# Windowed attention ahead of a mixture of experts: a 64-row score product, a third V buffer, paced weight loads and a later zero fill

**Trace summary.** How to read it: one execution, slowest core, us unless ns; L and a number is a source line. 1 busy time by engine, 2 the same in 40 slices (tenths; PEclk the granted TensorE clock), 3 DMA queues, 4 the chain that set the end, 5 groups by cost and what they waited for, 6 DMA issues and landing times.

```text
span 1182.0 us, 19543 instructions
## 1 busy us (share of the span) xinstructions
PE 1127.5 (95%) x6316; PEld 994.6 (84%) x6317; DVE 412.2 (35%) x703; ACT 293.3 (25%) x675; POOL 484.0 (41%) x334
## 2 busy tenths in 40 slices
PE   7999439999999999999999999999999999999998
PEld 6999427888888888888888888999999999999997
DVE  6677452222222222222222234332332423323322
ACT  5777402111111121121111112221121221211211
POOL 5893054168975749392968328610010010100000
PEclk9999759999999999999999999999999999999999
DMA  8999338647642424242433322220020020200000
GB/s 254 298 314 278 67 108 271 205 157 258 197 133 81 141 79 134 71 150 66 141 122 124 98 80 80 89 61 21 1 80 0 10 70 0 80 0 0 27 1 27
DMA packets 62637, 129.26 MB, mean 109 GB/s; under 512 B 12784, under 2 KB 20976, under 8 KB 62608
## 3 DMA queue, kind: packets, MB, share of 16 engines
q0 software_dynamic: 18128, 64.42, 18.4%
q1 hardware_dynamic: 32240, 42.17, 10.9%
q10 hardware_dynamic: 12240, 22.29, 5.6%
HBM read 94.21 MB, written 34.64 MB: 109 GB/s over the span
## 4 chain that ended last, share of the span: by engine, by line
PE 91%; DMA 3%; SPq 2%; DVE 2%; issue 1%; ACT 1%; POOL 1%; ACTq 0%; DVEq 0%; POOLq 0%
PE bank L485 14%; PE bank L487 14%; PE bank L486 14%; PE bank L592 4%; PE bank L594 4%; PE bank L593 4%; PE wide L592 4%; PE wide L594 4%; PE wide L593 4%; PE wide L539 3%; PE wide L610 3%; PE wide L612 3%; PE wide L611 3%; PE bank L421 2%; PE wide L447 2%; PE bank L502 2%
## 5 line engine op out<-in xcount | busy, mean ns | idle before, releaser
L1012 POOL TENSOR_TENSOR wts<-stage,cfs 128x1024 fp32r<-128x1024 f32 x82 | 156.0, 1902 | 141.5 <-PE bank L487 132.1
L1014 POOL TENSOR_TENSOR wts<-stage,wts 128x1024 fp32r<-128x1024 f32 x82 | 196.8, 2400 | 6.4
L784 DVE TENSOR_TENSOR hid<-wide,hid 128x512 fp32r<-128x512 f32 x86 | 59.5, 692 | 266.9 <-ACT hid L916 266.9
L485 PE MATMUL bank<-wts,xin 128*128 x344 | 140.8, 409 | 2.9 <-DVE xin L778 2.9
L485 PE MATMUL bank<-wts,hid 128*128 x344 | 139.5, 406 | 0.4 <-issue 0.4
L916 ACT CAST hid<-wide 128x512 fp32r<-128x512 f32 x86 | 50.5, 587 | 348.9 <-PE wide L539 324.2
L487 PE MATMUL bank<-wts,xin 128*128 x344 | 136.9, 398 | 0.0
L486 PE MATMUL bank<-wts,xin 128*128 x344 | 136.8, 398 | 0.0
L487 PE MATMUL bank<-wts,hid 128*128 x344 | 135.8, 395 | 0.0
L486 PE MATMUL bank<-wts,hid 128*128 x344 | 135.8, 395 | 0.0
L1100 POOL DMA_INDIRECT rest<-ysort,posi x36 | 34.3, 953 | 247.7 <-PE bank L575 237.9
(11 more groups left out here) (125 smaller groups left out, 1925.8 us busy)
## 6 DMA issues: line engine op xcount, KB each, us to landing
stage<-wexp POOLq DMA_DIRECT2D x64, 512.0 KB, 4.1
xsort<-rest SPq DMA_DIRECT2D x43, 256.0 KB, 3.2
ysort<-rest ACTq DMA_DIRECT2D x43, 256.0 KB, 2.0
rest<-xsort ACTq DMA_DIRECT2D x42, 256.0 KB, 2.7
stage<-wffn POOLq DMA_DIRECT2D x18, 512.0 KB, 3.9
arena<-vt SPq DMA_DIRECT2D x24, 260.0 KB, 4.7
arena<-kt SPq DMA_DIRECT2D x24, 256.0 KB, 4.1
arena<-qt SPq DMA_DIRECT2D x48, 96.0 KB, 4.5
```

Of the source, the lines that this page charges most:

```text
L485: pe.matmul(dst, lhs[:, 0, c, :], w_hi_at, start=first, stop=False)
L784: nc.vector.tensor_tensor(hT[:, 1, cs, :], wide[0][:, half, :].rearrange("p (c i) -> p c i", c=4), hT[:, 0, cs, :].bitcast(F32), ALU.subtr ...
L1012: nc.gpsimd.tensor_tensor(hi, stage[u][:], cvec(K_ONE, 1).to_broadcast([P, CH]), ALU.mult).then_inc(w_hi, 1)
L1014: nc.gpsimd.tensor_tensor(lo, stage[u][:], hi.bitcast(F32), ALU.subtract).then_inc(w_lo, 1)
```

**Old kernel.**

- time, median of 3 runs: 1184.28 us (1184.15 to 1184.87)
- the profiled execution, its own time: 1183.78 us
- its span in the profile: 1182.0 us
- busy: PE, PEld, DVE, ACT, POOL: 1127.5, 994.6, 412.2, 293.3, 484.0 us
- attention, first to last score product: 8 to 122 us
- routing: about 135 to 165 us
- experts and feed-forward: from 165 us on

**Reference program.**

```python
# attention: B, H, S, D = 4, 8, 576, 64
scores = scale * np.matmul(q, k.transpose(0, 1, 3, 2))
scores = np.where(masks, scores, -1e9)       # window 32; heads 4..7: dilation 4
scores = scores - np.max(scores, axis=-1, keepdims=True)
attn = np.exp(scores)
attn = attn / (np.sum(attn, axis=-1, keepdims=True) + 1e-09)
x = np.matmul(attn, v)                       # -> 2304 x 512
# experts: E, F = 8, 1024
noisy = x @ w_gate + np.log1p(np.exp(x @ w_noise)) * noise
top2 = np.argpartition(-noisy, 2, axis=1)[:, :2]
# for each of the two experts of a token, weighted by a softmax over the two:
out[mask] += top2_w[mask, k, None] * (np.maximum(x[mask] @ w1[e], 0.0) @ w2[e])
# feed-forward: 512 -> 1536 -> 512
g = x @ w_gate
y = (g * (1.0 / (1.0 + np.exp(-g))) * (x @ w_val)) @ w_out
```

**Modification.**

- The score product contracts over the 64 rows of one head, and takes the two heads of a pair in turn, rows 0 to 63 and rows 64 to 127, each into its own bank. Q is loaded once, in one transfer, with no zero half. The product of a tile waits until both halves of the last one are masked.
- x of tile t-2 is turned between the two halves of the probabilities. ScalarE takes both halves of the exponentials in a row and then copies the logits, with one instruction for two.
- V has three buffers, and its load is issued two tiles ahead.
- The first loads are reordered: K and Q of tile 0, then the masks, then K and Q of tile 1.
- The loads of expert weights are held back: chunk n (below 16) waits for the scores of about tile 3n/2 - 2.
- The zero rows of ysort are written in one transfer behind the loads of the logits: 7 tiles of 128 rows, where 9 stores were spread over attention.

```diff
+VB = 3
...
-        q_sb = [part(HEADS * QT).rearrange("p (s a i) -> p s a i", s=2, a=PAIRS) for _ in range(2)]
+        q_sb = [part(PAIRS * QT).rearrange("p (a i) -> p a i", a=PAIRS) for _ in range(2)]
...
-        v_sb = [part(HEADS * VW).rearrange("p (h d) -> p h d", h=HEADS) for _ in range(2)]
+        v_sb = [part(HEADS * VW).rearrange("p (h d) -> p h d", h=HEADS) for _ in range(VB)]
...
             def load_q(t, u):
-                for s in range(2):
-                    rows = slice(HEAD * s, HEAD * (s + 1))
-                    sp.dma_start(q_sb[u][rows, s], qt[bass.ds(t, 1), rows].rearrange("o p (a i) -> p (o a) i", a=PAIRS)).then_inc(qk_in[u], 16)
+                sp.dma_start(q_sb[u], qt[bass.ds(t, 1)].rearrange("o p (a i) -> p (o a) i", a=PAIRS)).then_inc(qk_in[u], 16)
...
+            load_k(0, 0)
+            load_q(0, 0)
             sp.dma_start(masks, cm).then_inc(mask_in, 16)
-            load_k(0, 0)
-            sp.wait_ge(q_zero, 1)
-            load_q(0, 0)
+            load_k(1, 1)
+            load_q(1, 1)
             sp.dma_start(cfs[:], cf).then_inc(const_in, 16)
+            load_v(0, 0)
             sp.dma_start(wgate[:], wgn).then_inc(const_in, 16)
-            load_v(0, 0)
+            load_v(1, 1)
             sp.dma_start(cbf[:], cb).then_inc(r_const, 16)
-            load_k(1, 1)
-            sp.wait_ge(q_zero, 2)
-            load_q(1, 1)
...
             def step(j, u, j3, c):
...
-                if not isinstance(t, int) and u == 0:
-                    sp.wait_ge(z_made, 1)
-                    sp.dma_start(ysort[bass.ds((j + (MT + 1 - TILES // 2)) * P, P), :], zeros).then_inc(z_out, 16)
...
-                if exists(t + 1):
+                if exists(t + 2):
                     if exists(t - 1):
                         sp.wait_ge(pv, 2 * t)
-                    load_v(t + 1, 1 - u)
+                    load_v(t + 2, (c + 2) % VB)
...
             load_logits(slice(early_tt, TT))
+            sp.wait_ge(z_made, 1)
+            sp.wait_ge(l_in, 64)
+            spare = 2 * N // P
+            sp.dma_start(ysort[spare * P:MT * P].rearrange("(t p) d -> p t d", p=P),
+                         zeros.unsqueeze(1).to_broadcast([P, MT - spare, D])).then_inc(z_out, 16)
...
                 if exists(t):
-                    pe.wait_ge(qk_in[u], 48 * (j + 1))
+                    pe.wait_ge(qk_in[u], 32 * (j + 1))
+                    if after(t):
+                        pe.wait_ge(masked, 2 * t)
+                    for a in range(PAIRS):
+                        for s in range(2):
+                            rows = slice(HEAD * s, HEAD * (s + 1))
+                            mm = pe.matmul(ps_s[s][0:QT, a * P:(a + 1) * P], q_sb[u][rows, a, :], k_sb[u][rows, a, :],
+                                           start=True, stop=True)
+                            if a == PAIRS - 1:
+                                mm.then_inc(scores, 1)
...
-                for s in range(2):
-                    if exists(t):
-                        if after(t):
-                            pe.wait_ge(masked, 2 * t - 1 + s)
-                        for a in range(PAIRS):
-                            mm = pe.matmul(ps_s[s][0:QT, a * P:(a + 1) * P], q_sb[u][:, s, a, :], k_sb[u][:, a, :],
-                                           start=True, stop=True)
-                        mm.then_inc(scores, 1)
+                def turn_probs(s):
...
+                turn_probs(0)
                 if exists(t - 2):
...
+                turn_probs(1)
...
                 exponentials(0)
+                exponentials(1)
                 if exists(t - 2):
                     act.wait_ge(logits, t - 1)
-                    nc.scalar.copy(x_sb[(c - 2) % XB][:, 0:16], ps_l[0:QT, 0:16])
-                    nc.scalar.copy(x_sb[(c - 2) % XB][:, ROW - 16:ROW], ps_l[0:QT, 16:32]).then_inc(l_copied, 1)
-                exponentials(1)
+                    nc.scalar.copy(x_logits[(c - 2) % XB],
+                                   ps_l[0:QT, 0:32].rearrange("p (k r) -> p k r", k=2)).then_inc(l_copied, 1)
...
             def load(n, m, u, src):
                 if not (isinstance(n, int) and n < 2):
                     pool.wait_ge(w_lo, n - 1)
+                if isinstance(n, int) and n < 2 * PER:
+                    pool.wait_ge(scores, 2 * min(3 * n // 2 - 2, TILES))
                 pool.dma_start(stage[u][:], src).then_inc(w_in[u], 16)
```

More of the change, by code:

```diff
@@ L118, in build @@
         rinv = sb("rinv", [QT, 2, PAIRS])
-        ARENA = 10060 + TPB * PAIRS * P // 2
+        ARENA = 9820 + TPB * PAIRS * P // 2
         early = ExitStack()
@@ L145, in later @@
             return rest[:, a:a + n]
-        q_sb = [part(HEADS * QT).rearrange("p (s a i) -> p s a i", s=2, a=PAIRS) for _ in range(2)]
+        q_sb = [part(PAIRS * QT).rearrange("p (a i) -> p a i", a=PAIRS) for _ in range(2)]
         k_sb = [part(PAIRS * P).rearrange("p (a i) -> p a i", a=PAIRS) for _ in range(2)]
-        v_sb = [part(HEADS * VW).rearrange("p (h d) -> p h d", h=HEADS) for _ in range(2)]
+        v_sb = [part(HEADS * VW).rearrange("p (h d) -> p h d", h=HEADS) for _ in range(VB)]
         probs = [part(HEADS * P, QT).rearrange("p (s k) -> p s k", s=HEADS) for _ in range(2)]
         probsT = part(HEADS * QT).rearrange("p (s i) -> p s i", s=HEADS)
+        x_at = at[0]
         x_sb = [part(ROW, QT) for _ in range(XB)]
@@ L163, in build @@
         zeros = part(D)
+        x_logits = [arena[0:QT, x_at + c * ROW:x_at + c * ROW + 2 * (ROW - 16)]
+                    .rearrange("p (k r) -> p k r", k=2)[:, :, 0:16] for c in range(XB)]
         masks = part(TPB * PAIRS * P // 2, QT).bitcast(BF16)
@@ L220, in build @@
         qk_in = [sem(f"qk_in{i}") for i in range(2)]
-        v_in = [sem(f"v_in{i}") for i in range(2)]
-        q_zero = sem("q_zero")
+        v_in = [sem(f"v_in{i}") for i in range(VB)]
         z_made = sem("z_made")
@@ L322, in load_q, with load_v @@
             def load_q(t, u):
-                for s in range(2):
-                    rows = slice(HEAD * s, HEAD * (s + 1))
-                    sp.dma_start(q_sb[u][rows, s], qt[bass.ds(t, 1), rows].rearrange("o p (a i) -> p (o a) i", a=PAIRS)).then_inc(qk_in[u], 16)
-            def load_v(t, u):
-                sp.dma_start(v_sb[u], vt[bass.ds(t, 1)].rearrange("o p (h d) -> p (o h) d", h=HEADS)).then_inc(v_in[u], 16)
+                sp.dma_start(q_sb[u], qt[bass.ds(t, 1)].rearrange("o p (a i) -> p (o a) i", a=PAIRS)).then_inc(qk_in[u], 16)
+            def load_v(t, w):
+                sp.dma_start(v_sb[w], vt[bass.ds(t, 1)].rearrange("o p (h d) -> p (o h) d", h=HEADS)).then_inc(v_in[w], 16)
+            load_k(0, 0)
+            load_q(0, 0)
             sp.dma_start(masks, cm).then_inc(mask_in, 16)
-            load_k(0, 0)
-            sp.wait_ge(q_zero, 1)
-            load_q(0, 0)
+            load_k(1, 1)
+            load_q(1, 1)
             sp.dma_start(cfs[:], cf).then_inc(const_in, 16)
+            load_v(0, 0)
             sp.dma_start(wgate[:], wgn).then_inc(const_in, 16)
-            load_v(0, 0)
+            load_v(1, 1)
             sp.dma_start(cbf[:], cb).then_inc(r_const, 16)
-            load_k(1, 1)
-            sp.wait_ge(q_zero, 2)
-            load_q(1, 1)
             sp.dma_start(noise_sb, noise).then_inc(r_const, 16)
@@ L439, in step @@
                     mm.then_inc(x_turned, 1)
+                turn_probs(1)
                 if exists(t - 1):
-                    pe.wait_ge(v_in[1 - u], 16 * (j + (u - 1) // 2 + 1))
+                    pe.wait_ge(v_in[(c - 1) % VB], 16 * (j3 + (c - 1) // VB + 1))
                     if exists(t - 2):
@@ L447, in step @@
                             mm = pe.matmul(ps_o[0:QT, s, a * VW:(a + 1) * VW], probsT[:, PAIRS * s + a, :],
-                                           v_sb[1 - u][:, 2 * a + s, :], start=True, stop=True)
+                                           v_sb[(c - 1) % VB][:, 2 * a + s, :], start=True, stop=True)
                         mm.then_inc(pv, 1)
@@ L669, in step @@
                         ALU.mult).then_inc(normed, 1)
-            for u in range(2):
-                nc.vector.memset(q_sb[u][HEAD:P, 0], 0.0)
-                nc.vector.memset(q_sb[u][0:HEAD, 1], 0.0).then_inc(q_zero, 1)
             nc.vector.memset(zeros, 0.0).then_inc(z_made, 1)
@@ L865, in step, with exponentials @@
                 t = 2 * j + u
+                def exponentials(s):
+                    if exists(t):
+                        act.wait_ge(rowmax, 2 * t + s + 1)
+                        for h in range(PAIRS * s, PAIRS * (s + 1)):
+                            pr = probs[u][:, h, :]
+                            e = nc.scalar.activation(pr, pr, ACT.Exp, bias=nmax[:, h:h + 1])
+                        e.then_inc(expd, 1)
                 if exists(t - 1):
@@ L872, in step @@
                                        ps_pt[:, s, 0:PAIRS * QT].rearrange("p (a i) -> p a i", a=PAIRS)).then_inc(p_copied, 1)
-                def exponentials(s):
```

(12 more changed lines are left out.)

**Forecast.** TensorE was taken to set the pace in attention, with DMA binding close behind. Tiles 9 us, stalls about 3 and the start 1 sum to 13 us: 1171 us, 8 in 10 between 1163 and 1179.

**Effect.** Faster: a run takes 1.2% less time than it did.

| | before | after |
|---|---|---|
| time, median | 1184.57 us | 1171.29 us |
| lowest to highest of 4 runs | 1184.15 to 1186.27 | 1170.75 to 1174.69 |
| the profiled execution, its own time | 1183.78 us | 1174.69 us |
| its span | 1182.0 us | 1172.9 us |

The ratio is 0.9882, 95% interval 0.9865 to 0.9899: 12 to 16 us faster. The profiled execution of after is the slowest of its four, so its trace may show a disturbance that the others lack.

A forecast was written before the change was run, and what follows sets the result against it.

The forecast's parts named there:

- 1.3 us instead of 1.82: Score product in attention: 16 matmuls at 80 ns each, 0.5 us less per tile, leaving 4.3 us of TensorE.
- 80 ns for each of the 16 instructions: Score product: weight loads seem to set about 80 ns per matmul, taken from the V product's 83 ns.
- 4.4 us per tile: Attention tile time expected after the change, against 4.78 us before, with TensorE at 4.3 us of it.
- bind near 4.2 us: DMA engines in attention: 97% busy at 311 GB/s; about a fifth fewer bytes per unit of work.
- Fewer stalls: Late loads in attention: about 3 us of stalls go with the deeper V buffer and the pacing.
- The start: First loads of attention: K and Q go ahead of the masks, which gains 1 us.
- way to slower: TensorE waits more between shorter products, its clock halves; 24 tiles at up to 4 us more, about 1260 us; slower 0.04.
- The rest was to shift only: Routing and experts behind attention should only shift, with no gain of their own.
- sum of 13 us: Whole kernel: 9 us from the tiles, about 3 us from stalls and 1 us at the start.
- 24 x 0.38 = 9: Attention tiles: 24 tiles gain 0.38 us each, 9 us in all.

**Why the prediction was right, and where it was not.**

**The main cause is the two heads running side by side in the score product.** The forecast said that TensorE alone set 4.78 us per tile, and that a product over 64 rows with the two heads in turn would take 1.3 us instead of 1.82. It takes 1.05 us, and the tile 4.44 to 4.45 us. The kernel before with that one change, with the same bytes per tile (Q in one transfer instead of two), fell from 1186.58 to 1176.94 us, a ratio of 0.9919 (0.9895 to 0.9943) where the whole change has 0.9882.

The 64 rows give nothing by themselves. With the 64-row products kept but one head behind the other, and TensorE at full pace, the 16 instructions took 1.56 us and the tile 4.96, more than the 4.78 before the change. The starts in the traces show why. In the same rows, instructions start 109 ns apart, with 128 rows and with 64 alike. With the heads in turn, two start 7 ns apart in different halves of the array, and such a pair follows every 109 ns. The 1.56 us lie below 1.82 since the first head's run and the second's overlap in the middle, where they meet: the last instruction starts 1362 ns behind the first, where 109 ns a step throughout would make it 1713. So all of the 0.77 us comes from work in different rows at the same time: 0.26 us with one such meeting, 0.77 with the heads in turn throughout.

A single matmul is no cheaper either. These are the durations of the score product, before (L421), after (L420), and head by head in the loop (L422):

```profile
L421 PE MATMUL bank<-arena x384: 271/273/527, 8.0 to 123.2; 128*96 128x128 f32 x192
```

```profile
L420 PE MATMUL bank<-arena x384: 269/269/526, 4.0 to 115.9; 64*96 64x128 f32 x192
```

```profile
L422 PE MATMUL bank<-arena x384: 269/269/526, 3.9 to 121.3; 64*96 64x128 f32 x192
```

The columns are the shortest, median and longest duration in ns, and all three medians lie within 4 ns. The Trainium skill, in "TensorE: Matmul & The Clock Gate", section "The mechanism", says that a weight load overlaps matmuls in flight only where its row group is another. The overlap in different rows is what this trace shows; the "only" it does not bear out, for in the kernel before, with all 128 rows in use, weight loads start every 109 ns while the matmul ahead of them has 272 ns to run (the ends of matmuls are modelled in the profile).

**The size of that step missed, in two parts that nearly cancelled.** The forecast took 80 ns for each of the 16 instructions, from the V product's 83 ns, as if weight loads stood one behind the other in any rows. But the V product's instructions use all rows, and here two weight loads start 7 ns apart; the 16 took 66 ns each. That would have left a tile at 4.78 - 0.77 = 4.01 us. Three things took 0.43 us back: the V product stands 0.21 us longer on the chain, since it waits for ScalarE's copy of the first half of the turned probabilities; the first turn behind the scores takes 0.48 instead of 0.33 us; and 0.07 us of waiting lie ahead of the V product. The forecast had 0.1 us for all such losses. So the 4.4 us per tile came out by luck in part.

**The order of the turns gave nothing that can be seen.** It turns x between the two halves of the probabilities, so that the second half of the exponentials is no longer waited for; TensorE then waits for the copy instead. With the old order of turns in the changed kernel the tile took 4.44 us as well. The forecast gave it nothing of its own.

**The transfers did not bound the tile.** The forecast had the DMA engines, 97% busy at 311 GB/s, bind near 4.2 us once a fifth of the bytes was gone. Its working does not hold together, as 97% of 4.78 us less a fifth is 3.7 us. And the bytes did not have to go: with the new score product alone the tile fell to 4.44 us with the old bytes (337 GB/s x 4.44 us is 1.50 MB a tile, 311 x 4.78 is 1.49 MB). A busy share of 0.97 at 311 GB/s was no ceiling.

**Fewer stalls: the 3 us are not settled, and the cause given for them is not shown.** The forecast took 3 us for the third V buffer and the paced weights. What waits cost can be read between the scores of the fourth tile (tile 3) and those of the last (tile 23), one trace each:

| kernel | tile 3 starts, us | to tile 23, us | above twenty undisturbed tiles, us |
|---|---|---|---|
| before | 21.4 | 99.9 | 4.3 |
| whole change | 21.4 | 93.7 | 4.9 |
| before, with the new score product alone | 22.9 | 89.7 | 0.9 |
| changed, with all the old transfers | 22.0 | 91.8 | 3.0 |
| changed, old order of turns | 23.6 | 89.0 | 0.2 |
| changed, three tiles head by head | 22.8 | 90.3 | 0 |
| changed, 18 tiles head by head | 22.6 | 98.0 | 0 |

An undisturbed tile is 4.78 us before and 4.44 after, with 0.51 more where it went head by head. With the new transfers the waits cost nearly nothing in three traces of four, which speaks for the forecast; but they cost 4.9 us in the fourth, and only 0.9 us in one with all the old transfers. With all the old transfers in the changed kernel the ratio was 0.9903 instead of 0.9882, with overlapping intervals. Which of the three parts (third V buffer, paced weights, later zeros) does anything was not tried, nor what the single Q transfer does.

**The start gave nothing instead of 1 us.** The first scores begin at 4.05 us instead of 7.96, as K and Q now go ahead of the masks. Then VectorE waits for the masks until 7.31 us, and TensorE stands idle until 9.46 us and goes on at half pace: 2.02 us for the second tile's scores and 2.79 for the first V product, which take 1.05 and 1.54 us later. It keeps that until about 18 us. The kernel before starts later and also at half pace, but turns its first probabilities, at 12.87 us, at full pace. At tile 3 the two are level, and the table has tile 3 at 22.0 to 23.6 us in four other traces with the new order of loads, so there 0.6 to 2.2 us were lost. With the old order of loads and the new score product tile 3 began at 22.9 us, with an idle gap of 2.26 us and half pace behind it. This step failed since it counted the loads, and not the wait for the masks and the half pace of TensorE with the short products.

**The forecast's way to slower is real, but the changed kernel does not go it.** It said that a granted clock at half would make about 1260 us. With the score product head by head from the first tile on, TensorE stayed at half pace through all of attention, a tile took 8.74 us, and the kernel 1267.64 us. The price was about right. The condition was not: the engine did not wait between its products, it was busy 25.00 of 25 us. In the changed kernel the pace fell once, behind a late store: TensorE had stood still for 1.49 us ahead of 38.17 us, and the granted clock was 0.75 of full speed from 37 to 41 us and 0.50, the 1.2 GHz level, from 41 to 45 us (V product 2.44 us, scores 1.96 us). The Trainium skill says in the same page, section "HAM oscillation — how this bites in real kernels", that a wait for a transfer can bring the clock down, so that the work behind it starts slow; this piece of the trace agrees, with a wait behind a store.

**The rest was to shift only, and in this pair of traces 3 us more came.** Between the scores of the last tile and the first expert tile the changed kernel took 43.6 us instead of 45.1, and 1014.2 us instead of 1015.6 from there to the end. The second part is in part that the first expert matmuls stayed at their slow 0.43 us until 164.89 us, 3.4 us from their start at 161.53, where before it was 5.5 us. It is no steady gain: with the old order of turns, and the same work behind attention, it was 1015.5 us.

So the forecast's sum of 13 us came out at 13.3 in the medians, but not by its terms. In the profiled pair the tiles gave 20 x 0.34 = 6.8 us where the forecast had 24 x 0.38 = 9, waits took 0.6 back where it had 3 us of gain, the start gave 0 instead of 1, and 2.9 us came from behind attention, where it had none. That makes 9.1 us; the rest lies between the profiled runs and the medians, 3.4 us of it in the changed kernel.

**What to carry to other kernels.**

Where two products each fill half of the rows of the array, don't pad them with zeros; issue them in turn, so that neighbours lie in different rows. Expect the gain from pairs that run at the same time, not from a shorter single matmul, and none from the 64 rows themselves. Look next at who feeds the step behind: here 0.21 us per tile went to waiting for a copy that had been hidden under the second half of the old score product. And compare the duration of an untouched matmul before judging such a change, for the order also decided whether TensorE reached full pace during attention.

**What the runs showed of the hardware.**

- Head by head from the start, TensorE, busy without a gap from 17 to 203 us, ran at half pace; the same order entered at full pace stayed there through its 18 tiles, 90 us. Why the pace did not rise is not known from these runs. The 16 score instructions at half pace took 2.92 us head by head and 1.96 us side by side.
- The clock column read 1.00 in stretches where matmuls took up to twice as long (75 to 100 us of that run, and 12 to 18 us of the changed kernel), while behind the late store it fell to 0.50 as the durations grew. Both stretches lie ahead of the first clock change that the trace holds, at 258.7 us in that run and at 18.5 us in the changed kernel, and the first expert matmuls of that run went from 0.43 to 0.23 us at just that point. So 1.00 ahead of the first change says nothing, and the durations are the witness there.
- An fp32 matmul instruction of 128 columns takes 269 ns with 64 rows and 273 ns with 128, and in the same rows the next starts 109 ns behind it in both cases. In different halves of the rows, two start 7 ns apart.
